# An mLSTM with a channel-mixing MLP: one order of steps over all batches, the next batch's mixing among the last down-projections, output gates opened once per batch, banks given out as they come free

### What is the reference?

```python
for t in range(S):                          # mLSTM, per batch and head
    m_new = np.maximum(f[t] + m, i[t])
    f_stab, i_stab = np.exp(f[t] + m - m_new), np.exp(i[t] - m_new)
    C = f_stab * C + i_stab * outer(v[t], k[t])
    n = f_stab * n + i_stab * k[t]
    y[t] = sigmoid(o[t]) * (C @ q[t]) / np.maximum(np.abs(n @ q[t]), 1.0)
# x: (B, S, 320), the heads side by side
u = x + (x.transpose(0, 2, 1) @ U @ V).transpose(0, 2, 1)
out = u + np.maximum(u @ w_ch1, 0.0) @ w_ch2
```

### What was edited?

All engines follow one list over all batches, in which every step carries its batch. The six parts of `down` of a batch's second block are taken out of the interleaving and stand behind the next batch's mLSTM; among them stand `z`, the first three `mix` and the first three `turn` of that next batch. The remaining three `mix` follow the first three `up`. The rest of the MLP's units is dealt over 48 gaps, chunk 0's included. For the first boundary (batch 0) `z`, `mix` and `turn` stand by themselves ahead of batch 1's first `scores`. Both halves of the output gates are opened in chunk 0, with one exponential behind them, and a batch's gates are loaded a batch ahead. A PSUM bank is given out to the use whose turn it is in the order in which banks come free, and a use waits for the bank's last user only.

```diff
-def mlp_units():
-    def turns_between(blk, units):
-        mixed = []
-        for k, unit in enumerate(units):
-            mixed += [(("turn", blk, k), BT)] + unit if blk == 0 else unit + [(("turn", blk, k), BT)]
-        return mixed
-    units = [(("z",), 4 * NC * DM)]
-    units += [(("mix", c), DM) for c in range(TB)]
-    units += [(("turn", 0, k), BT) for k in range(KD)] + [(("mix", c), DM) for c in range(TB, NC)]
+def mlp_units(b):
+    units = []
     for blk in range(NBLK):
-        units += [(("up", blk, m), 8 * BT) for m in range(NM)]
-        downs = [[(("down", blk, t, part), 3 * NM * DM // 2) for part in range(2)] for t in range(TB)]
-        units += sum(downs, []) if blk else downs[0] + [(("turn", 1, k), BT) for k in range(KD)] + sum(downs[1:], [])
+        for m in range(NM):
+            units.append((("up", b, blk, m), 8 * BT))
+            if blk == 0 and m < TB:
+                units.append((("mix", b, TB + m), DM))
+        if blk == 0:
+            for t in range(TB):
+                units += [(("down", b, blk, t, part), 3 * NM * DM // 2) for part in range(2)]
+                if t == 0:
+                    units += [(("turn", b, 1, k), BT) for k in range(KD)]
     return units
-USE = {}
-for unit, _ in mlp_units():
-    if unit[0] != "down" or unit[3] == 0:
-        USE[unit[:3]] = len(USE)
-USES = len(USE)
-HIGH = {use: n for n, use in enumerate(use for use in USE if use[0] in ("z", "turn", "up"))}
-HIS = len(HIGH)
-def steady_steps():
-    units = mlp_units()
-    head, units = [step for step, _ in units[:1 + NC + KD]], units[1 + NC + KD:]
-    mixes, turns, later_mixes = head[1:1 + TB], head[1 + TB:1 + TB + KD], head[1 + TB + KD:]
+def close_mlp(b):
+    following = b < B - 1
+    steps = [("down", b, 1, 0, 0), ("down", b, 1, 0, 1)]
+    if following:
+        steps.append(("z", b + 1))
+    steps.append(("down", b, 1, 1, 0))
+    if following:
+        steps += [("mix", b + 1, 0), ("mix", b + 1, 1)]
+    steps.append(("down", b, 1, 1, 1))
+    if following:
+        steps.append(("mix", b + 1, 2))
+    steps.append(("down", b, 1, 2, 0))
+    if following:
+        steps += [("turn", b + 1, 0, 0), ("turn", b + 1, 0, 1)]
+    steps.append(("down", b, 1, 2, 1))
+    if following:
+        steps.append(("turn", b + 1, 0, 2))
+    return steps
+def attention_steps(b, units):
     total = sum(cost for _, cost in units)
-    gaps = [[] for _ in range(3 + GAPS * (NC - 1))]
+    gaps = [[] for _ in range(GAPS * NC)]
     done = 0
     for step, cost in units:
         gaps[int((done + cost / 2) * len(gaps) / total)].append(step)
         done += cost
     left = iter(gaps)
-    steps = [("z",), ("decay", 0, 0), ("decay", 0, 1), ("scores", 0), *mixes, ("update", 0), ("weigh", 0, 0), *turns,
-             ("weigh", 0, 1), ("values", 0, 0), *later_mixes, ("values", 0, 1), *next(left),
-             ("combine", 0), *next(left), ("finish", 0), *next(left)]
-    for c in range(1, NC):
-        steps += [("decay", c, 0), ("scores", c), *next(left), ("weigh", c, 0), *next(left), ("decay", c, 1),
-                  *next(left), ("weigh", c, 1)]
-        if c == OGRP:
-            steps += [("open", 1), ("open", 2)]
-        steps += [*next(left), ("inter", c)]
+    steps = []
+    for c in range(NC):
+        steps += [("decay", b, c, 0), ("scores", b, c), *next(left), ("weigh", b, c, 0), *next(left),
+                  ("decay", b, c, 1), *next(left), ("weigh", b, c, 1)]
+        if c == 0:
+            steps += [("open", b, 0), ("open", b, 1)]
+        steps += next(left)
+        if c > 0:
+            steps.append(("inter", b, c))
         if c < NC - 1:
-            steps.append(("update", c))
-        steps += [("values", c, 0), ("values", c, 1), *next(left), ("combine", c), *next(left)]
-        steps += [*next(left), ("finish", c), *next(left)]
+            steps.append(("update", b, c))
+        steps += [("values", b, c, 0), ("values", b, c, 1), *next(left), ("combine", b, c), *next(left)]
+        steps += [*next(left), ("finish", b, c), *next(left)]
     return steps
...
+    steps += [("finish", 0, NC - 1)] + [("split_w", i) for i in down_pieces]
+    return steps + [("z", 0)] + [("mix", 0, c) for c in range(TB)] + [("turn", 0, 0, k) for k in range(KD)]
+def all_steps():
+    steps = first_steps()
+    for b in range(1, B):
+        steps += attention_steps(b, mlp_units(b - 1)) + close_mlp(b - 1)
+    return steps + [step for step, _ in mlp_units(B - 1)] + close_mlp(B - 1)
+STEPS = all_steps()
+def use_of(step):
+    return step[:4] if step[0] == "down" else step
+BANK = {}
+BEFORE = {}
+MADE = {}
+HIGH = {}
+DONE = {}
+def place_uses():
+    last = [None] * MBANKS
+    freed = list(range(MBANKS))
+    for at, step in enumerate(STEPS):
+        use = use_of(step)
+        if step[0] not in ("z", "mix", "turn", "up", "down"):
+            continue
+        if use not in BANK:
+            BANK[use] = min(range(MBANKS), key=lambda n: freed[n])
+            BEFORE[use] = last[BANK[use]]
+            last[BANK[use]] = use
+            freed[BANK[use]] = len(STEPS) + MBANKS
+        if step[0] == "down" and step[4] == 0:
+            continue
+        freed[BANK[use]] = MBANKS + at
+        MADE[use] = len(MADE) + 1
+        DONE[use] = len(DONE) + 1
+        if step[0] in ("z", "turn", "up"):
+            HIGH[use] = len(HIGH) + 1
+place_uses()
...
-                if c < OGRP:
-                    if not first(b):
-                        load_o(b, c + OGRP)
-                    if not (isinstance(b, int) and b == B - 1):
-                        load_o(b + 1, c)
+                if b < B - 1:
+                    load_o(b + 1, c)
...
-                    elif kind == "open" and a[0] == 0:
-                        open_gates(0, 0)
-                    elif kind == "open" and a[0] == 1:
-                        open_gates(ab, 1)
-                        if isinstance(ab, int):
-                            exp_table(1)
-                    elif kind == "open" and not (isinstance(ab, int) and ab == B - 1):
-                        open_gates(ab + 1, 0)
-                        exp_table(0)
...
+                elif kind == "open":
+                    open_gates(*a)
+                    if a[1] == 1:
+                        exp_table()
...
-            def bank_free(b, use):
-                pe.wait_ge(mlp_done, b * USES + USE[use] + 1)
-            def used(b, use):
-                pe.wait_ge(mlp_done, MBANKS + b * USES + USE[use] + 1)
+            def bank_free(use):
+                if BEFORE[use]:
+                    pe.wait_ge(mlp_done, DONE[BEFORE[use]])
+            def used(use):
+                pe.wait_ge(mlp_done, DONE[use])
```

More of the change, by code:

```diff
@@ L287, in bank @@
         def bank(use, n):
-            return ps_mlp[USE[use] % MBANKS][:, 0:n]
+            return ps_mlp[BANK[use]][:, 0:n]
         def turned_parts(k):
@@ L304, in at_chunk @@
                 return b, c
-            return None if isinstance(b, int) and b == B - 1 else (b + 1, c - NC)
+            return None if b == B - 1 else (b + 1, c - NC)
         def first(b):
-            return isinstance(b, int) and b == 0
+            return b == 0
         def cols(kind, c, b):
@@ L398, in reload @@
                     load(*at_chunk(b, c + RING))
-                if c < OGRP:
-                    if not first(b):
-                        load_o(b, c + OGRP)
-                    if not (isinstance(b, int) and b == B - 1):
-                        load_o(b + 1, c)
+                if b < B - 1:
+                    load_o(b + 1, c)
             def store(b, t):
-                u = USE["down", t // TB, t % TB]
-                sp.wait_ge(mlp_done, MBANKS + b * USES + u + 1)
+                sp.wait_ge(mlp_done, DONE["down", b, t // TB, t % TB])
                 sp.dma_start(out[bass.ds(b * NC + t, 1)].rearrange("a p n -> p (a n)"),
                              out_sb[:, t % 2]).then_inc(out_done[t % 2], 16)
[L412 to L421, removed]
             load_qk(0, 0)
@@ L447, in _ @@
             load(0, 2)
-            for kind, *a in first_steps():
+            for kind, *a in STEPS:
                 if kind == "scores":
[L450 to L454, removed]
+                    reload_qk(*a)
+                elif kind == "decay" and a[2] == 1:
+                    reload_g(*a[0:2])
+                elif kind == "weigh" and a[0] == 0 and a[2] == 0:
+                    load_weights(a[1])
                 elif kind == "finish":
[L456 to L459, removed]
+                    reload(*a)
+                elif kind == "down" and a[3] == 1:
+                    store(a[0], a[1] * TB + a[2])
             for done in out_done:
@@ L522, in split_w @@
                 pool.tensor_tensor(lo, raw, hi.bitcast(F32), ALU.subtract).then_inc(up_split, 1)
[L524 to L544, removed]
             for c in range(GRING):
@@ L550, in _ @@
             pool.wait_ge(block_arrived, 16)
-            run(first_steps(), 0)
```

(202 more changed lines are left out.)

74 lines of the change are left out of this document (22 added, 52 removed).

### Where does the old version spend its time?

One profiled execution on the slowest core, in us unless ns is written; L12 is line 12 of the kernel. 1 busy time (PEld: TensorE's weight loads), 2 busy tenths in 40 slices (PEclk: granted clock), 3 DMA queues, 4 the chain that ended last, 5 costly groups with the idle time before them and its releaser, 6 DMA issues.

```text
span 419.8 us, 6558 instructions
## 1 busy us (share of the span) xinstructions
PE 379.5 (90%) x2530; PEld 358.8 (85%) x2530; DVE 186.4 (44%) x365; ACT 154.5 (37%) x383; POOL 121.3 (29%) x135
## 2 busy tenths in 40 slices
PE   0598586599999999999999999999999997999997
PEld 0487576479999999889999999799999996899997
DVE  7225645655532553564523553565335433432330
ACT  0464437144453650243437430454533501221210
POOL 0227877202531430232342512034423300000000
PEclk9999999999999999999999999899999999799999
DMA  4899874323346135225532433332440000000001
GB/s 128 272 276 294 297 207 140 95 84 90 92 160 182 33 112 164 65 83 163 171 99 102 132 99 108 105 93 91 128 145 2 0 33 16 2 0 34 16 2 47
DMA packets 25390, 45.78 MB, mean 109 GB/s; under 512 B 3767, under 2 KB 19407, under 8 KB 25359
## 3 DMA queue, kind: packets, MB, share of 16 engines
q1 hardware_dynamic: 25359, 45.36, 35.3%
HBM read 41.32 MB, written 4.03 MB: 108 GB/s over the span
## 4 chain that ended last, share of the span: by engine, by line
PE 79%; DVE 10%; DMA 4%; ACT 4%; issue 2%; SPq 1%; POOL 0%; DVEq 0%; POOLq 0%; ACTq 0%
PE ps_intra L687 11%; PE ps_mlp L777 8%; PE ps_mlp L779 8%; PE ps_mlp L778 8%; PE ps_mlp L757 7%; PE ps_scores L674 7%; PE ps_mlp L758 6%; PE ps_mlp L759 6%; PE ps_mlp L725 4%; PE ps_inter L697 4%; PE ps_mlp L761 3%; PE ps_mlp L762 3%; PE ps_update L708 2%; PE ps_mlp L744 2%; DMA block<-block_in 2%
## 5 line engine op out<-in xcount | busy, mean ns | idle before, releaser
L944 DVE SCALAR_TENSOR_TENSOR h_lo<-ps_mlp,h_hi 128x384 fp32r<-128x384 f32 x80 | 43.7, 548 | 77.5 <-ACT h_hi L595 77.5
L777 PE MATMUL ps_mlp<-w_down_hi,h_hi 128*128 128x320 f32 x240 | 75.7, 315 | 0.4 <-DVE ut_lo L939 0.4
L595 ACT ACTIVATE h_hi<-ps_mlp 128x384 fp32r<-128x384 f32 x80 | 38.8, 487 | 98.1 <-PE ps_mlp L762 98.1
L779 PE MATMUL ps_mlp<-w_down_hi,h_lo 128*128 128x320 f32 x240 | 74.2, 309 | 0.0
L778 PE MATMUL ps_mlp<-w_down_lo,h_hi 128*128 128x320 f32 x240 | 74.2, 309 | 0.0
L577 ACT ACTIVATE probs<-g_max,gate_cols 128x128 f32<-128x128 f32 x192 | 59.8, 390 | 30.4 <-PE ps_intra L687 26.3
L687 PE MATMUL ps_intra<-v_sb,probs 128*128 128x41 f32 x384 | 57.3, 315 | 4.5 <-DVE probs L890 3.2
L687 PEld LDWEIGHTS ps_intra<-v_sb,probs 128*128 128x128 f32 x384 | 55.1, 227 | 6.6 <-DVE probs L890 4.0
L757 PE MATMUL ps_mlp<-ut_hi,w_up_hi 128*128 128x384 f32 x160 | 57.1, 357 | 0.4 <-DVE h_lo L944 0.3
L758 PE MATMUL ps_mlp<-ut_lo,w_up_hi 128*128 128x384 f32 x160 | 55.0, 344 | 0.0
L759 PE MATMUL ps_mlp<-ut_hi,w_up_lo 128*128 128x384 f32 x160 | 54.8, 343 | 0.0
(11 more groups left out here) (79 smaller groups left out, 516.3 us busy)
## 6 DMA issues: line engine op xcount, KB each, us to landing
g_max<-gate_rows SPq DMA_DIRECT2D x24, 512.0 KB, 4.8
qk_sb<-qk_pairs SPq DMA_DIRECT2D x48, 160.0 KB
q_all<-q_heads SPq DMA_DIRECT2D x24, 180.0 KB, 2.6
v_sb<-v_rows SPq DMA_DIRECT2D x24, 164.0 KB, 3.4
k_sb<-k_rows SPq DMA_DIRECT2D x24, 160.0 KB, 2.6
o_sb<-o_rows SPq DMA_DIRECT2D x24, 160.0 KB, 3.6
out<-out_sb SPq DMA_DIRECT2D x24, 160.0 KB, 1.8
scratch<-w_up SPq DMA_DIRECT2D x3, 640.0 KB, 10.5
```

The costliest lines, as they stand in the source:

```text
L595: act.activation(out_ap, in_ap, func).then_inc(mlp_hi, 1)
L777: pe.matmul(o, h_hi[:, m, ts], w_down_hi[:, m], start=(m == 0), stop=False)
L779: last = pe.matmul(o, h_lo[:, m, ts], w_down_hi[:, m], start=False, stop=(m == NM - 1))
L944: dve.scalar_tensor_tensor(out=h_lo[:, m], in0=bank(use, BT), scalar=0.0, in1=h_hi[:, m].bitcast(F32), op0=ALU.max, op1=ALU.subtract).then ...
```

### What were the times without the change?

| | |
|---|---|
| median of 3 runs | 419.9 us (419.34 to 420.04) |
| the profiled execution's own time | 421.62 us, span 419.8 us |
| busy TensorE matmul, weight load | 379.5 us (90%), 358.8 us (85%) |
| busy VectorE, ScalarE, GpSimd | 186.4 (44%), 154.5 (37%), 121.3 us (29%) |
| chain that ended last, by engine | PE 79%, DVE 10%, DMA 4%, ACT 4%, issue 2% |
| mean granted TensorE clock | 0.988 |

### Faster or slower?

Run time went up by 0.76%.

The changed kernel takes 423.19 us (median of 6 runs, 421.88 to 425.03) against 420.07 us of the kernel before: ratio 1.0076, 95% interval 1.0047 to 1.0105. It is slower by 3.2 us (0.0076 x 420.07); 3.1 us faster was forecast. Run again on another chip it gave 1.0074 (1.0041 to 1.0107).

What follows compares the result with a forecast made beforehand. TensorE was taken to set the time, so only idle and low-clock time could be won back. Terms of -4.5, -2.2, -0.3, +1.6, +0.8 and +1.5 summed to -3.1 us: 416.8 us, range 413.6 to 420.3.

Steps and rivals of the forecast that it cites:

- The mLSTM chunks also lose about a fifth of their filling: Inside the mLSTMs: some 18 of 98 us of filling lost a batch, with +1.5 us allowed for short waits.
- One sigmoid stretch instead of two frees ScalarE: Opening of the output gates: it frees ScalarE, which TensorE does not wait for; no time entered in the sum.
- The clock: Time at lowered clock won back: 3.4 us after the last batch's head, 1.7 us at batch 2's head.
- The first boundary: Where batch 1's mLSTM begins: z, mix and turn lose covering work, +1.6 us waits, perhaps +0.8 us for half clock.
- Z's own time: At the first boundary: z itself still takes 5.76 us behind its wait of 4.36 us.
- The last head: Start of the last batch's mixing: TensorE idles 1.05 us for z and 1.08 us for mixed rows; 1.1 us net gain.
- the next two boundaries: Heads of batches 1 and 2: gains of 0.3 us, and of 0.5 us idle time beside the clock's share.
- The strongest way to the other side: In the mLSTM chunks: thinner filling exposes 0.4 us in each of 18, 7 us, ending at 421.5 us; slower 0.16.

### Why was the prediction wrong?

**The direction.** Forecast were 416.8 us, faster by 3.1 us; measured were 423.19 us, ratio 1.0076 to the kernel before. The main cause is a wait that the sum did not hold. Inside each mLSTM the three transposes (turns) of the MLP's second block now stand between `combine` and the next down-projection, with no other work for TensorE between. The next down must wait until VectorE has made the low half of the turned rows, and VectorE has the five operations of `combine` ahead of it. TensorE waits 1.47 us there in each of three batches, 4.8 us in all (with 0.37 us in the last batch) for 0.37 before. With the turns alone dealt otherwise, the kernel took 416.19 us, 0.9929 of the kernel before. With only `combine` moved behind them each wait fell to 0.37 us and the ratio to 1.0006. Either repair alone takes back the whole measured loss or nearly so.

**"The mLSTM chunks also lose about a fifth of their filling ... I allow +1.5 us for short waits"** is the step that failed: this term was to hold everything that dealing the units anew costs inside the mLSTMs, and it measured 7.6 us. Thin filling itself, the waits for probabilities in late chunks, costs 1.24 us, so that part had its size. The rest, 4.4 us for the wait behind the turns and 2.0 us for the gates' opening (below), was put at nothing. In the two profiled executions this term misses by 6.1 us, and the whole forecast by 6.0 us (-3.1 for +2.9), while the other terms' misses cancel. The cost was priced by share of work instead of being read from the new list: which result does the next TensorE step need, and what stands ahead of it on VectorE? (The share itself, 18 of 98 us, rests on no row; the rows of before put one batch's turns 88.2 us behind the last one's.)

**"One sigmoid stretch instead of two frees ScalarE, which is not what TensorE waits for"** failed too. The stretch of 4.7 us (two table loads of 1.28 us, sigmoids 1.90 us) moved to where ups follow closely. TensorE's waits for the ups' low halves, which VectorE makes from ScalarE's high halves, grew from 0.30 to 2.26 us. With the opening in two steps at chunk 3 put back the kernel came to 1.0002 of the kernel before, 3.1 us less than the changed one; the waits explain 1.7 us of that. The one opening in the old order of steps cost nothing (1.0003). An engine with much idle time overall can still be late.

**The clock** was credited in full: 3.4 us at the last head and 1.7 us at batch 2's, from one profiled execution at a mean clock of 0.988. The low clock does leave these two heads. But over 78 runs of the kernel before the mean granted clock is 0.995, with 36 runs at 1.000; over 18 runs of the changed kernel it is 0.998. By an estimate from these means the change gives back 0.003 x 420 = 1.3 us, not 5.1. In the runs at full clock the kernel before takes 417.7 us and the changed one 422.3 us in the mean: 4.6 us apart. That is less than the 6.2 us of added waits, and where the rest goes is open.

**The first boundary**, where batch 0's z, mixes and turns now stand by themselves, was put at +1.6 us of waits and 0.8 us of clock. The waits rose by 1.3 us (2.35 for 1.01), and the clock lost there an estimated 1.7 us in the profiled execution (0.80 and 0.78 over 4 us each): 3.0 us for 2.4. The clock loss is not certain: in the kernel with only the gates' opening changed, the same bare head ran at 1.00 in the profiled execution. Z's own time, 6.35 us for 5.76, is no effect of the change, since with this same head it took 4.85 us in that kernel. Putting mLSTM work back there alone won nothing measurable (1.0070), as the gates' opening then stood in front of other work.

**What held.** The last head won 0.96 us of waits (1.1 forecast) and the next two boundaries 1.63 us (0.8 forecast). The idea of the change is right: with turns, gates, first boundary and last head mended and the downs still held back, the kernel took 412.58 us, 0.9802 of the kernel before. When in that kernel z, mixes and turns were taken out from among the down-projections and left bare, the ratio rose to 1.0115. The strongest way to the other side named thin filling, 0.4 us in each of 18 chunks. Slower it was, but by a few crowded places and not by all chunks, so its 421.5 us is near the measured time by luck; by its own terms (-3.1 - 1.5 + 7) it would also have been 422.3 us.

### What carries over to other kernels?

When steps are dealt anew, write out the new list and read, for every step of the bound engine that consumes a result just made, what covers the hand-over and what stands ahead of its maker in that engine's queue. Put long stretches of a helper engine (table switches, activations over many columns) beside work that needs nothing of it. Before a low clock is credited as a gain, look at the clocks of all runs, since one profiled execution may show a loss that half the runs do not have.

### What did the runs show of the hardware?

The granted clock falls in some executions of one and the same kernel and not in others: 36 of 78 runs of the kernel before have 1.000 and 24 have 0.988 (on the chip with the most runs of it these take 417.5 and 421.5 us in the mean). In the kernel in which z, mixes and turns stood bare behind the downs at all three later boundaries, the clock was 1.00 behind the first later boundary and 0.50, the level of 1.2 GHz, behind the second, with the same two waits of 1.06 and 1.08 us ahead. What decides it is open; the traces of the kernels with a head among the downs show no low clock at that head.

At the first boundary z took 6.35 us in the changed kernel and 3.39 us at the last head of the kernel before, with a recorded clock of 1.00 over 81 to 88 us in the former; single matmuls of that line last between 0.43 and 0.87 us there. In every kernel profiled this z takes 4.85 to 6.39 us, whatever stands around it. So the recorded clock does not tell all of this slow stretch, which follows a wait of 4.3 us; why it is slow is open.

A change of activation table costs 1.28 us in these rows: the high half ended at 97.93, the load stood from 97.94 to 99.22 and the sigmoid began at 99.24. The Trainium skill (ScalarE: Activation LUTs, What ACT_TABLE_LOAD costs) gives about 1283 ns for the load, as here, and a drain of about 1380 ns with it, of which this trace shows nothing.
